# Opening with one slice quarter first and two token tiles per F tile, and the later experts' slices in three and a half passes

**Profile.** The page is one execution under the profiler, slowest core; times in us unless marked ns, Lnnn a source line. Parts: engine busy times, 40 slices in busy tenths (PEclk is TensorE's granted clock), DMA queues, the critical chain, the costliest instruction groups (busy, mean ns, idle before and its releaser), DMA issues.

```text
span 1087.0 us, 18925 instructions
## 1 busy us (share of the span) xinstructions
PE 1078.2 (99%) x7789; PEld 879.7 (81%) x7789; DVE 483.4 (44%) x951; ACT 312.9 (29%) x677; POOL 8.4 (1%) x20
## 2 busy tenths in 40 slices
PE   8999999999999999999999999999999999999998
PEld 8999963667788888888888888888888888888886
DVE  6898853425654343344324332433344333433332
ACT  5566531411223333232213221222222222221210
POOL 1000000100000000000000000000000000000000
PEclk9999999999999999999999999999999999999999
DMA  7676289957330110011001100110011001001111
GB/s 275 215 272 228 96 292 389 347 179 214 110 97 20 39 39 1 1 39 39 1 1 39 39 2 1 39 39 1 1 46 33 1 1 49 10 1 39 39 49 48
DMA packets 35344, 91.60 MB, mean 84 GB/s; under 512 B 5184, under 2 KB 5440, under 8 KB 35264
## 3 DMA queue, kind: packets, MB, share of 16 engines
q1 hardware_dynamic: 35264, 90.42, 24.8%
HBM read 82.02 MB, written 4.72 MB: 80 GB/s over the span
## 4 chain that ended last, share of the span: by engine, by line
PE 99%; DVE 0%; issue 0%; POOL 0%; ACT 0%; POOLq 0%
PE ps L1234 16%; PE ps L1233 16%; PE ps L1232 16%; PE pj L1234 8%; PE pj L1233 8%; PE pj L1232 8%; PE pj L1214 6%; PE pj L878 4%; PE ps L915 4%; PE pj L946 3%; PE pj L1166 1%; PE ps L1128 1%; PE ps L893 1%; PE pj L961 1%; PE ps L1091 1%; PE pj L1091 1%
## 5 line engine op out<-in xcount | busy, mean ns | idle before, releaser
L795 DVE SCALAR_TENSOR_TENSOR hsp<-pj,hsp 128x384 fp32r<-128x384 f32 x383 | 191.3, 551 | 520.7 <-ACT hsp L523 520.6
L523 ACT ACTIVATE hsp<-pj 128x384 fp32r<-128x384 f32 x383 | 162.8, 492 | 647.2 <-PE pj L1214 647.2
L1234 PE MATMUL ps<-w2hl,hsp 128*128 128x512 f32 x768 | 301.4, 392 | 0.0
L1233 PE MATMUL ps<-w2hl,hsp 128*128 128x512 f32 x768 | 300.4, 391 | 0.0
L1232 PE MATMUL ps<-w2hl,hsp 128*128 128x512 f32 x768 | 299.6, 390 | 0.0
L1234 PEld LDWEIGHTS ps<-w2hl,hsp 128*128 128x128 f32 x768 | 144.1, 188 | 30.6
L1232 PEld LDWEIGHTS ps<-w2hl,hsp 128*128 128x128 f32 x768 | 144.2, 188 | 29.6 <-issue 1.1
L1233 PEld LDWEIGHTS ps<-w2hl,hsp 128*128 128x128 f32 x768 | 144.1, 188 | 27.9
L1234 PE MATMUL pj<-w2hl,hsp 128*128 128x512 f32 x384 | 150.7, 392 | 0.0
L1233 PE MATMUL pj<-w2hl,hsp 128*128 128x512 f32 x384 | 150.2, 391 | 0.0
L1232 PE MATMUL pj<-w2hl,hsp 128*128 128x512 f32 x384 | 149.7, 390 | 0.0
(11 more groups left out here) (193 smaller groups left out, 709.8 us busy)
## 6 DMA issues: line engine op xcount, KB each, us to landing
wslot<-in_moe_w_dram SPq DMA_DIRECT2D x68, 512.0 KB, 6.1
w1late<-in_moe_w_dram SPq DMA_DIRECT2D x56, 256.0 KB, 5.2
w2raw<-in_moe_w_dram SPq DMA_DIRECT2D x56, 256.0 KB, 2.8
vb<-in_v_dram SPq DMA_DIRECT2D x8, 650.0 KB, 3.9
qT<-in_q_dram SPq DMA_DIRECT2D x8, 576.0 KB, 3.8
out_dram<-acc SPq DMA_DIRECT2D x16, 256.0 KB, 2.0
kT<-in_k_dram SPq DMA_DIRECT2D x7, 576.0 KB, 6.0
a_all<-ast SPq DMA_DIRECT2D x28, 128.0 KB, 2.4
```

The source lines that it names most:

```text
L523: A(hsp[par][:, 0, ft, :], hidden_bank(n, ft)[:, :CH], ACT.Relu).then_inc(h_hi, 1)
L795: V.scalar_tensor_tensor(out=hsp[par][:, 1, ft, :], in0=hidden_bank(n, ft)[:, :CH], scalar=0.0, in1=hsp[par][:, 0, ft, :].bitcast(FP32), o ...
L1233: M(ps[4 + tt][:, :], hi, w[:, 1, ft, :], start=False, stop=False)
L1234: ins = M(ps[4 + tt][:, :], lo, w[:, 0, ft, :], start=False, stop=(ft == FT - 1))
```

**Timings so far.**

| | before |
|---|---|
| median of 3 runs | 1088.8 us (1087.64 to 1089.5) |
| profiled execution, its own time | 1089.22 us |
| span of the profiled execution | 1087.0 us |
| PE busy | 1078.2 us (99%) |
| DVE, ACT, POOL busy | 483.4, 312.9, 8.4 us |
| granted TensorE clock, mean | 0.999 |
| chain that ended last | PE 99% |

**Reference program.**

```python
c = softmax(logits, axis=1)              # 2304 x 32
x = c @ slot_out                         # slot_out 32 x 512
P = sinkhorn(exp(x @ w_gate - max))      # 2304 x 8, 8 rounds
for e in range(8):
    h = maximum(x @ w1[e], 0.0)          # w1[e] 512 x 1024
    out += P[:, e:e + 1] * (h @ w2[e])   # w2[e] 1024 x 512
```

**Patch.** In the opening, the first quarter of expert 0's slice is computed directly into four strips (`a_spread`) ahead of most of the packed quarters; the first two F tiles of `first` run before the rest of the slice is made; the other three quarters are spread afterwards. The first chunk's products then take two token tiles per F tile (`opening_tiles`), where the first tile had gone through all F tiles alone, and the h of the next chunk begins before the last two F tiles. Twelve of 14 warming transposes behind the first mixture go (6, 4 and 4 before, 2 now). The late passes hold four units each: passes 0 and 1 as before with experts 1 to 4, pass 2 both halves of experts 5 and 6, pass 3 expert 7 in four units of 256 columns. The moves from `ast` to `a_all` become 48 where there were 28.

```diff
-LATE_PASSES = [(0, [1, 2, 3, 4]), (1, [1, 2, 3, 4]), (0, [5, 6, 7]), (1, [5, 6, 7])]
+LATE_PASSES = [[(e, 0) for e in (1, 2, 3, 4)], [(e, 512) for e in (1, 2, 3, 4)], [(5, 0), (6, 0), (5, 512), (6, 512)], [(7, 256 * i) for i in range(4)]]
+LATE_WIDTH = [512, 512, 512, 256]
-FIRST_BANKS = [0, 1, 2, 5, 6, 0, 1, 2]
+FIRST_BANKS = [0, 1, 6, 0, 1, 7, 2, 6]
+FIRST_AFTER = [0, 0, 0, 1, 2, 0, 0, 3]
+INSIDE = 2
-HELD = 5
+HELD = 2
...
@@ SyncE
                 if p >= 2:
-                    done = LATE_PASSES[1 if p == 2 else 3][1]
-                    sp.wait_ge(a_hi, 6 if p == 2 else 8)
-                    sp.wait_ge(a_lo, 6 if p == 2 else 8)
-                    for g, e in enumerate(done):
-                        move_a(sp, g, e)
+                    for moved in ([1] if p == 2 else [2, 3]):
+                        sp.wait_ge(a_hi, 5 + moved)
+                        sp.wait_ge(a_lo, 5 + moved)
+                        move_a(sp, moved)
@@ ScalarE
-            act.wait_ge(chunk_used, BEFORE_LATE)
-            A(aq[:, :], ps[4][:, :F // 4], ACT.Copy).then_inc(aq_stored, 1)
-            w2_first(0)
-            for g in range(4):
+            def a_quarter(g):
                 act.wait_ge(a_copied, g + 1)
-                A(a_all[:, 0, F // 4 * g:F // 4 * (g + 1)], ps[4 + g][:, :F // 4], ACT.Copy).then_inc(a_hi, 1)
+                A(a_all[:, 0, F // 4 * g:F // 4 * (g + 1)], quarter(g), ACT.Copy).then_inc(a_hi, 1)
+            a_quarter(0)
...
-            w2_first(1)
             for ft in range(FT):
+                w2_first(ft)
                 hidden(0, 0, [ft])
-                if 0 < ft < FT - 1:
-                    w2_first(ft + 1)
+                if ft == 0:
+                    act.wait_ge(chunk_used, BEFORE_LATE)
+                    A(aq[:, :], ps[7][:, :F // 4], ACT.Copy).then_inc(aq_stored, 1)
+                if ft == HELD - 1:
+                    for g in range(1, 4):
+                        a_quarter(g)
@@ TensorE
+            def a_spread(kt):
+                w = chunk(2 * CHUNKS + kt)
+                for r in range(4):
+                    ins = M(ps[4][NS * r:NS * r + NS, :F // 4], sT[:, kt, :], w[:, :F // 4], start=(kt == 0), stop=(kt == KT - 1))
+                if kt == KT - 1:
+                    ins.then_inc(a_copied, 1)
...
             for kt in range(KT):
-                a_tile(kt)
-            gate([0, 1])
-            keep_warm(4, ps[6])
-            pe.wait_ge(aq_stored, 1)
-            for g in range(4):
-                rows = slice(NS * g, NS * g + NS)
-                M(ps[4 + g][:, :F // 4], gsel[rows, :], aq[rows, :], start=True, stop=True).then_inc(a_copied, 1)
-            gate([2, 3]).then_inc(gate_ready, 1)
+                a_spread(kt)
+                if kt == 0:
+                    a_tile(0)
+            a_tile(1)
...
+            def opening_tiles():
+                for ft in range(FT):
+                    if ft == FT - 2:
+                        first(1, 1, PARTS[0], a_all[:, 0, :])
+                    pe.wait_ge(h_lo, ft + 1)
+                    pe.wait_ge((w2_split, w2_pool)[ft % 2], ft // 2 + 1)
+                    for tt in range(INSIDE):
+                        ins = products(0, 0, ft, tt)
+                        if ft == FT - 1:
+                            ins.then_inc(o_ready, 1)
+                    if 2 * ft + HELD < FT:
+                        first_opening(2 * ft + HELD)
+                        first_opening(2 * ft + HELD + 1)
...
-            keep_warm(6, ps[0])
             for ft in range(HELD):
-                if ft % 2 == 0:
-                    pe.wait_ge(a_lo, ft // 2 + 1)
-                first(0, 0, [ft], a_all[:, 0, :], bank_used=False)
-            pe.wait_ge(a_lo, 4)
-            keep_warm(4, ps[7])
+                first_opening(ft)
+            for kt in range(2, KT):
+                a_tile(kt)
+            gate([0, 1])
+            pe.wait_ge(aq_stored, 1)
+            for g in range(1, 4):
+                rows = slice(NS * g, NS * g + NS)
+                M(quarter(g), gsel[rows, :], aq[rows, :], start=True, stop=True).then_inc(a_copied, 1)
+            gate([2, 3]).then_inc(gate_ready, 1)
+            keep_warm(2, ps[4])
             pair(0, first_pair=True)
```

More of the change, by code:

```diff
@@ L39 @@
 PARTS = [range(0, 3), range(3, 6), range(6, 8)]
-LATE_PASSES = [(0, [1, 2, 3, 4]), (1, [1, 2, 3, 4]), (0, [5, 6, 7]), (1, [5, 6, 7])]
+LATE_PASSES = [[(e, 0) for e in (1, 2, 3, 4)], [(e, 512) for e in (1, 2, 3, 4)], [(5, 0), (6, 0), (5, 512), (6, 512)], [(7, 256 * i) for i in range(4)]]
+LATE_WIDTH = [512, 512, 512, 256]
+FIRST_MOVES = 16 * 16
+ALL_MOVES = FIRST_MOVES + 16 * 32
 LATE_STEPS = [2, 4, 6, 9]
 W2_FROM = 10
-FIRST_BANKS = [0, 1, 2, 5, 6, 0, 1, 2]
+FIRST_BANKS = [0, 1, 6, 0, 1, 7, 2, 6]
+FIRST_AFTER = [0, 0, 0, 1, 2, 0, 0, 3]
+INSIDE = 2
 COMBINE_BANKS = [2, 3, 0, 6, 1]
@@ L71, in late_count @@
 def late_count(p, kt):
-    return sum(KT * len(es) for _, es in LATE_PASSES[:p]) + kt * len(LATE_PASSES[p][1])
+    return 4 * (KT * p + kt)
 def late_pass(step):
@@ L250, in hidden_bank, with quarter @@
             return ps[ft % HB]
+        def quarter(g):
+            return ps[(4, 6, 7, 2)[g]][:, :F // 4]
         def xt_psum(q):
@@ L290, in load_chunk, with move_a @@
                 eng.dma_start(wslot[s][:, :], w1b_c[0, n - 2 * CHUNKS]).then_inc(slot_loaded[s], 16)
-        def move_a(eng, g, e):
-            for r in range(4):
-                eng.dma_start(a_all[NS * r:NS * r + NS, e, :].bitcast(FP32), ast[NS * g:NS * g + NS, r // 2, :].bitcast(FP32)).then_inc(a_moved, 16)
+        def move_a(eng, p):
+            width = LATE_WIDTH[p]
+            for g, (e, col) in enumerate(LATE_PASSES[p]):
+                for r in range(4):
+                    at = 512 * (p % 2)
+                    dst, src = a_all[NS * r:NS * r + NS, e, col:col + width], ast[NS * g:NS * g + NS, r // 2, at:at + width]
+                    if p < 2:
+                        dst, src = a_all[NS * r:NS * r + NS, e, :], ast[NS * g:NS * g + NS, r // 2, :]
+                    eng.dma_start(dst.bitcast(FP32), src.bitcast(FP32)).then_inc(a_moved, 16)
         EARLY = BASE_SLOTS - LATE
@@ L355, in _ @@
             sp.wait_ge(chunk_used, 2 * CHUNKS)
-            for p, (nh, experts) in enumerate(LATE_PASSES):
+            for p, units in enumerate(LATE_PASSES):
+                width = LATE_WIDTH[p]
                 for kt in range(KT):
@@ L359, in _ @@
                         sp.wait_ge(chunk_used, BEFORE_LATE + late_count(p - 1, kt + 1))
-                    for g, e in enumerate(experts):
-                        sp.dma_start(w1late[4 * kt + g][:, :], w1b_c[e, kt][:, 512 * nh:512 * nh + 512]).then_inc(late_loaded[kt], 16)
+                    for g, (e, col) in enumerate(units):
+                        sp.dma_start(w1late[4 * kt + g][:, :width], w1b_c[e, kt][:, col:col + width]).then_inc(late_loaded[kt], 16)
                 if p == 1:
@@ L508, in w2_first, with a_rounded @@
                 A(w2hl[0][:, 0, w, :], w2first[:, w, :], ACT.Copy).then_inc(w2_hi, 1)
-            def a_rounded(half):
-                A(ast[:, 0, 512 * half:512 * half + 512], ps[7][:, :], ACT.Copy).then_inc(a_hi, 1)
-            act.wait_ge(chunk_used, BEFORE_LATE)
-            A(aq[:, :], ps[4][:, :F // 4], ACT.Copy).then_inc(aq_stored, 1)
-            w2_first(0)
-            for g in range(4):
+            def a_rounded(p):
+                at, width = 512 * (p % 2), LATE_WIDTH[p]
+                A(ast[:, 0, at:at + width], ps[7][:, :width], ACT.Copy).then_inc(a_hi, 1)
+            def a_quarter(g):
                 act.wait_ge(a_copied, g + 1)
-                A(a_all[:, 0, F // 4 * g:F // 4 * (g + 1)], ps[4 + g][:, :F // 4], ACT.Copy).then_inc(a_hi, 1)
+                A(a_all[:, 0, F // 4 * g:F // 4 * (g + 1)], quarter(g), ACT.Copy).then_inc(a_hi, 1)
+            a_quarter(0)
             def hidden(n, par, fts):
@@ L539, in pair @@
                             if p == 2:
-                                act.wait_ge(a_moved, 64 * 4)
+                                act.wait_ge(a_moved, FIRST_MOVES)
                             act.wait_ge(chunk_used, BEFORE_LATE + late_count(p, KT))
-                            a_rounded(p % 2)
+                            a_rounded(p)
                         if first and j >= NC:
@@ L557, in pair @@
                         if first:
-                            act.wait_ge(a_moved, 64 * (E - 1))
+                            act.wait_ge(a_moved, ALL_MOVES)
                         A(a_cur[:, :], a_all[:, e + 1, :].bitcast(FP32), ACT.Copy).then_inc(acur_stored, 1)
-            w2_first(1)
             for ft in range(FT):
+                w2_first(ft)
                 hidden(0, 0, [ft])
-                if 0 < ft < FT - 1:
-                    w2_first(ft + 1)
+                if ft == 0:
[4 more added lines that the diff above has]
+                        a_quarter(g)
             pair(0, first=True)
@@ L745, in w2_rest, with a_rest @@
```

(74 more changed lines are left out.)

**Estimate beforehand.** TensorE, busy for 99% of the span, was taken as the bound. The 1088.8 us less 1.85 in the late passes and 0.2 in the opening gave 1086.8 us, 8 in 10 between 1085.3 and 1088.6.

**Outcome.** About level: a run takes 0.15% less time than it did.

| | before | after |
|---|---|---|
| median, 20 runs each, side by side | 1089.59 us (1087.64 to 1092.37) | 1088.12 us (1085.97 to 1090.99) |
| ratio after to before | | 0.9985, 95% interval 0.9979 to 0.9992 |
| profiled execution, its own time | 1089.22 us | 1088.96 us |
| span of the profiled execution | 1087.0 us | 1086.8 us |
| first slice matmul to gate logits (the opening) | 19.10 us | 19.39 us |

The kernel is about 1.5 us faster. The two profiled executions differ by only 0.2 us: the one of after came to its first slice matmul 0.93 us later, before any changed instruction had run, then lost 0.29 us in the opening, gained 1.67 us in the late stretch and lost 0.25 us behind it (784.97 us against 784.72). So the stretches are compared from landmark to landmark, and not by the span.

What follows compares the result with a forecast made beforehand.

Steps and rivals of the forecast that it cites:

- Strips cost their width, not their number: Late passes: a part costs the same with 16 records as with 12, 1.92 us, next matmul starting 1.85 us after it.
- 1.85 us saved by the half width: Last late pass: 256 columns instead of 512 halve each of its two parts, 2 x 1.85 / 2 = 1.85 us.
- The opening gains 0.2 us: First slice matmul to end of the second token tile: ends at 217.5 instead of 217.66, 0.2 us less than 19.10.
- 12.45 us were forecast: Opening's products: once started they run unbroken for 12.45 us.
- The start of the products: Opening: the products begin near 205.1 in the trace, not 204.88, with the first slice matmul at 198.56.
- The two new waits: Opening: TensorE idles about 0.8 us for the first quarter, ready near 201.05, then 0.5 us for the packed copy.
- 1.7 added: Opening: four more spread rounds, as long as the four present ones, cost TensorE about 1.7 us.
- 1.5 and 1.0 removed: Opening: 12 of 14 warming transposes and one spreading matmul save about 1.5 us, stalls between products about 1.0 us.
- Two token tiles per F tile remove the waits for the two splitting engines: Opening's products: 1.37 us per F tile outruns the 0.9 us at which ScalarE and VectorE deliver; about 1.0 us saved.
- Fewer warming transposes lower the clock: Opening: a lowered clock until the products run doubles some 4 us of work, giving 1091 us; slower got 0.07.
- The moves bring nothing: Queue after the last pass: sixteen moves take 10 us but start 2 us sooner, w2 loads come as before; no gain.

**Why the prediction was right in the result and wrong in the opening.**

The main cause: the last late pass feeds TensorE 256 columns where it fed 512. The stretch with the late passes fell from 84.62 to 82.95 us. With the late passes changed alone it was 82.95 as well, and with the last pass multiplied 512 wide again, everything else kept, it was back at 84.65 and the time at 1.0003 of before (0.9993 to 1.0012). The whole change measured 0.9985 of before (0.9979 to 0.9992), 1088.12 against 1089.59 us; 1.5 us were gained where 2.0 were forecast. In the traces the two stretches give 1.67 - 0.29 = 1.38 us, against 1.85 + 0.2 forecast: one term close, the other with the wrong sign. The 1088.12 us lie within the forecast's 1085.3 to 1088.6, a range that a miss of 0.5 us in the opening hardly moves.

**Strips cost their width, not their number: held.** A part of 512 columns took 1.85 us with three experts and 1.85 to 1.86 with four units. The Trainium skill (TensorE: Matmul & The Clock Gate, section "Measured speedup vs the span model") says that each further tile packed into the array adds about 4 ns to the span of one matmul. This case's traces agree: the fourth strip added 0.01 us at most to a part, and both counts show 1.92 us in the timeline.

**1.85 us saved by the half width: the term was a little too large.** The forecast halved the whole part. A half-wide part takes 1.00 us and not 0.93, so there is a fixed piece of 2 x 1.00 - 1.85 = 0.15 us in each part that does not shrink. Two parts save 1.70 us; the stretch shows 1.67.

**The opening gains 0.2 us: wrong, it lost 0.29** (19.10 to 19.39 us). The other traces with the new opening agree: 19.37 us with the last pass 512 wide again, and 19.82 with the opening changed alone, of which 0.43 belong to a wait for a w1 load. Two terms missed:
- From the start of the products to the gate logits 12.45 us were forecast, by the pace of 0.2275 us of a product in the calm stretches. It took 12.75, the larger miss. No wait lies in it; the first product takes 0.32 us to the next start, and the last twelve take 0.231 each. It is 12.75 us with the old quarters too. Before has the slower pace as well, 2.78 us for the twelve products right behind its last three h matmuls and 2.73 for the next twelve, so the forecast took the pace from the wrong stretch. Why a product takes longer there was not isolated.
- The start of the products was forecast at +6.54 us after the first slice matmul (+6.32 before) and came at +6.64. The two new waits in it were forecast at 0.8 and 0.5 us and measured 0.69, for VectorE's half of the quarter, and 0.40, for the packed copy.

By its own terms the forecast was 6.54 + 12.45 = 18.99 us, a gain of 0.1 and not 0.2; and the costs and savings it lists (1.7 added, 1.5 and 1.0 removed, 0.8 and 0.5 of new waits) sum to a loss of 0.5 us, so the gain rested on the start and the pace alone. The transposes in that 1.5 us are no saving by themselves: twelve of them taken out of the kernel before shortened the opening by 0.08 us only, as they filled waits. What makes the opening a loss is the direct quarter. With all four quarters made the old way and the rest of the new opening kept the products start at +6.04, so making one quarter directly costs 0.60 us net: it adds 16 fp32 matmuls, as many as the four packed rounds, ahead of everything.

**Two token tiles per F tile remove the waits for the two splitting engines: held.** With one tile per F tile the new opening took 21.02 us, 1.63 more, all of it among the products. The saving was smaller than the 1.0 us forecast: products to gate logits took 12.78 us before with five h matmuls between them, and 12.75 after with nine, since fewer are made ahead. Four more at about 0.17 us each make the saving 0.7 us; the missing 0.3 is the pace above. With the old quarters the new opening took 18.79 us, 0.31 below before.

**Fewer warming transposes lower the clock, the forecast's strongest way to the other side: did not happen.** Taken out of the kernel before, they left the granted clock at 1.00 and the opening at 19.02 us, although TensorE idled 1.41 of 6 us. In after it idled 1.08 of 7 us there, at 1.00 too.

**The moves bring nothing: right in effect, wrong in the step.** The w2 loads behind them were to come as before. Sixteen moves did take 10 us and did begin 1.94 us sooner after the gate logits, but twelve had taken 7.49, so the loads came 0.58 us later. The forecast also left out that the engines' own work moves 1.67 us ahead of the loads. Together that is 2.25 of the 2.43 us by which ScalarE's wait grew, from 2.06 to 4.49 us. Of the 4.1 us of room (2.06 and 2.05 us of waiting before) nothing was left: its next relu started 0.27 us late, and TensorE had no wait behind it. That part was luck.

**What to carry to other kernels.**

Matmuls packed side by side in column strips of one width cost that width, with three strips as with four (1.85 us a part here), so an unfilled strip is paid for in full: regroup the units until every strip is full and narrow the last pass, and read the gain from one part of each width, fixed piece included. Work duplicated on the bottleneck engine to shorten a chain must beat the chain it replaces, so count its matmuls first; here 16 of them lost 0.6 us. Filler work that only covers a wait is no saving when it goes by itself. Take the pace of an instruction from a stretch with the same neighbours. When the effect is near a thousandth, compare stretches between landmarks inside the traces, and use the launch times only as a check.

**What the runs showed of the hardware.**

The late stretch repeats to 0.03 us from trace to trace. The opening repeats to 0.17 us with the old order (19.02 to 19.19 us in three traces, one of them without the transposes) and to 0.02 us with the new (19.37 and 19.39), apart from one trace with 0.43 us more of waiting for a load. What follows the late stretch takes 784.5 to 785.0 us in all eight traces. The time at which this kernel reaches its opening does not repeat: the first slice matmul came between 197.33 and 201.68 us. Until then TensorE was busy for 193.8 to 194.6 us in every trace, so the scatter is nearly all its idle time, 3.2 us in the earliest and 7.1 us in the latest.

In the trace of the late passes alone one wait ahead of the opening is for a weight load, at a time when the 16 DMA engines are fully busy. The second view is a window over 10 us; its last three figures are the granted clock, the busy share of the DMA engines and GB/s.

```profile
197.39 1.92 PE L1140 MATMUL ps<-wslot,hT 128*32 128x512 f32 x16 [1.31 <-DMA wslot<-in_moe_w_dram]
```

```profile
190.00:200.00 10.00, 8.58 (x76) 3.87 (x68) 0.79 (x2) 0.06 (x1) 0.00 (x0) 1.00 1.02 407
```

The scatter, of 4.35 us, is larger than the whole effect, and nearly as large as the spread of the launch times (5.0 us for after). The waits for this weight load come to between nothing and 1.6 us of it; what causes the rest was not tested.
